# Pairing heads in the transposes of k and q, and a new order on four engines, in a fused attention, expert and feed-forward kernel

**Trace summary.** How to read it: one execution, slowest core, us unless ns; L and a number is a source line. 1 busy time by engine, 2 the same in 40 slices (tenths; PEclk the granted TensorE clock), 3 DMA queues, 4 the chain that set the end, 5 groups by cost and what they waited for, 6 DMA issues and landing times. The chain is left out here.

```text
span 1183.9 us, 22379 instructions
## 1 busy us (share of the span) xinstructions
PE 1174.1 (99%) x7163; PEld 1059.1 (89%) x7163; DVE 978.2 (83%) x1380; ACT 821.1 (69%) x1574; POOL 569.1 (48%) x635
## 2 busy tenths in 40 slices
PE   9999999999999999999999999999999999999998
PEld 7888888878788998999989989899999999999997
DVE  6999999999789999999999998888534887883353
ACT  6999999999766877877778777655434754433343
POOL 7998888888334667666777762311101010000010
PEclk9999999999999999999999999999999999999999
DMA  2244333322123743764465105444237532203353
GB/s 75 62 138 120 107 101 107 90 76 60 32 63 119 256 161 135 267 257 144 161 225 176 55 14 187 118 138 121 74 100 231 172 105 67 81 27 86 114 165 105
DMA packets 101314, 144.83 MB, mean 122 GB/s; under 512 B 32136, under 2 KB 72840, under 8 KB 101200
## 3 DMA queue, kind: packets, MB, share of 16 engines
q1 hardware_dynamic: 94880, 112.96, 31.0%
q0 software_dynamic: 6160, 30.44, 7.8%
q10 hardware_dynamic: 160, 0.00, 0.0%
HBM read 205.83 MB, written 19.34 MB: 190 GB/s over the span
## 5 line engine op out<-in xcount | busy, mean ns | idle before, releaser
L996 ACT CAST w_hi<-w_raw 128x768 fp32r<-128x768 f32 (+1 forms) x294 | 249.7, 930 | 17.4 <-DMA w_raw<-moe_w_in 9.9
L1231 DVE TENSOR_TENSOR w_lo<-w_raw,w_hi 128x1024 fp32r<-128x1024 f32 x85 | 185.4, 2216 | 1.3 <-ACT w_hi L996 1.2
L811 POOL TENSOR_TENSOR w_lo<-w_raw,w_hi 128x1024 fp32r<-128x1024 f32 x41 | 103.0, 2515 | 101.0 <-ACT w_hi L996 101.0
L1239 DVE TENSOR_TENSOR w_lo<-w_raw,w_hi 128x768 fp32r<-128x768 f32 x127 | 134.3, 1119 | 0.0
L1759 POOL DMA_INDIRECT out_rows<-o_sb,out_index x4 | 4.1, 1013 | 266.2 <-DVE y_sb L2108 203.5
L436 ACT ACTIVATE probs<-ps_s,neg_max 112x448 f32<-112x448 f32 x192 | 123.1, 652 | 0.0
L506 DVE TENSOR_REDUCE neg_max<-ps_s 112x2 f32<-112x896 f32 x96 | 104.1, 1085 | 20.5 <-PE ps_s L298 20.4
L936 PE MATMUL ps_y<-w_hi,hT_hi 128*128 128x384 f32 x336 | 116.9, 348 | 0.0
L512 DVE TENSOR_TENSOR pT_lo<-ps_pt,pT_hi 112x448 fp32r<-112x448 f32 x192 | 113.6, 611 | 1.5 <-ACT pT_hi L445 1.3
L937 PE MATMUL ps_y<-w_lo,hT_hi 128*128 128x384 f32 x336 | 113.2, 337 | 0.0
L938 PE MATMUL ps_y<-w_hi,hT_lo 128*128 128x384 f32 x336 | 113.1, 337 | 0.0
(11 more groups left out here) (391 smaller groups left out, 3433.9 us busy)
## 6 DMA issues: line engine op xcount, KB each, us to landing
w_raw<-moe_w_in SPq DMA_DIRECT2D x80, 1536.0 KB
out_raw<-moe_w_out_in SPq DMA_DIRECT2D x63, 384.0 KB, 3.1
in_raw<-moe_w_in_in SPq DMA_DIRECT2D x16, 384.0 KB
raw_odd<-moe_w_in_in SPq DMA_DIRECT2D x16, 384.0 KB
qk_raw<-q_in SPq DMA_DIRECT2D x48, 112.0 KB, 2.0
qk_raw<-k_in SPq DMA_DIRECT2D x48, 112.0 KB, 2.2
v_raw<-v_in SPq DMA_DIRECT2D x48, 112.0 KB, 2.0
x_rows<-x_tok SPq DMA_DIRECT2D x48, 112.0 KB, 2.6
```

The lines of the kernel that those rows point to most:

```text
L811: pool.tensor_tensor(w1_lo[:, c, :], w1_raw[:, c, :], w1_hi[:, c, :].bitcast(F32), ALU.subtract).then_inc(s_w1plo, 1)
L996: act.copy(out[:, c, :], raw[:, c, :]).then_inc(s_hi, 1)
L1231: dve.tensor_tensor(w1_lo[:, c, :], w1_raw[:, c, :], w1_hi[:, c, :].bitcast(F32), ALU.subtract).then_inc(s_w1lo, 1)
L1239: dve.tensor_tensor(w2_lo[:, c, :], w2_raw[:, c, :], w2_hi[:, c, :].bitcast(F32), ALU.subtract).then_inc(s_w2lo, 1)
```

**Old kernel.**

- median of three runs: 1185.88 us (1185.65 to 3640.28)
- span of the profiled execution: 1183.9 us
- busy in the whole span: PE, DVE, ACT, POOL: 99%, 83%, 69%, 48%
- busy from 100 to 200 us: PE, DVE, ACT, POOL: 100.00, 94.15, 96.25, 86.38 us
- granted TensorE clock in that stretch: 1.00
- first matmul of scores: 15.81 us

**Computes.**

```python
# q, k, v: (4, 12, 448, 64); 48 heads (batch x head) in all
q_n, k_n = rmsnorm(q, g_q), rmsnorm(k, g_k)
scores = q_n @ k_n.T / sqrt(64)
attn = exp(scores - max(scores))
attn = attn / (sum(attn) + 1e-9)
x = attn @ v                         # then (B, H, S, D) -> (1792, 768)
x = moe(x, expert_emb, tau, w1, w2)  # 8 experts, top 1, 768 -> 1024 -> 768, relu
out = leaky(x @ w_in) @ w_out        # 768 -> 2048 -> 768
```

**Patch.** Two neighbouring heads share the partitions: a transposed key tile holds head a in one half and head b in the other, and so does the transposed query, which grows from 224 to 448 columns. Keys are no longer laid twice. A step works on four tiles, two of each head of the pair, so a pair takes two steps; its twelve score matmuls stand in one cluster. Keys of a pair are transposed in one step and queries in the next. The orders of TensorE, ScalarE, VectorE and GpSimd are written anew, with values two steps behind and outputs three, and the power for the reciprocal root is taken a step after its sum. Six buffers hold raw q and k where four did; x_tok holds 12 heads where it held 48, and a store waits for the store before it. The first step and the last are changed too: pair 0 is normed on VectorE, and the last two heads' values come together at the end.

```diff
-    LAG = 9
-    EARLY = 2
-    V_LAG = 5
+    RAW = 6
+    DIRECT = 6
...
-        q_n = [sb(f"q_n{u}", [R, T, D]) for u in range(2)]
+        q_n = [sb(f"q_n{u}", [R, T, 2, D]) for u in range(2)]
         k_nn = [sb(f"k_nn{u}", [R, T, 2, D]) for u in range(2)]
         v_hl = [sb(f"v_hl{u}", [R, T, 2, D], F32R) for u in range(2)]
         kT_hi = [sb(f"kT_hi{u}", [P, S], F32R) for u in range(2)]
         kT_lo = [sb(f"kT_lo{u}", [P, S], F32R) for u in range(2)]
-        qT_hi = [sb(f"qT_hi{u}", [P, S // 2], F32R) for u in range(2)]
-        qT_lo = [sb(f"qT_lo{u}", [P, S // 2], F32R) for u in range(2)]
-        neg_max = [sb(f"neg_max{u}", [R, T]) for u in range(2)]
-        sums = [sb(f"sums{u}", [R, T]) for u in range(2)]
+        qT_hi = [sb(f"qT_hi{u}", [P, S], F32R) for u in range(2)]
+        qT_lo = [sb(f"qT_lo{u}", [P, S], F32R) for u in range(2)]
+        neg_max = [sb(f"neg_max{u}", [R, 4]) for u in range(2)]
...
+            for s in range(N + 4):
+                if s + 9 < N:
+                    load_qk(s + 9)
+                if s < N:
+                    load_v(s)
+                if 0 <= s - 4 < N:
+                    store(s - 4)
...
+            def norm_k(m):
+                pool.wait_ge(s_r, 2 * m + 2)
+                if m > 1:
+                    pool.wait_ge(s_trk, m - 1)
                 for a in range(2):
-                    last = pool.tensor_tensor(k_nn[u][:, :, a, :], qk_raw[n % 4][:, 1, :, :], factors(u, 1), ALU.mult)
+                    n = 2 * m + a
+                    last = pool.tensor_tensor(k_nn[m % 2][:, :, a, :], qk_raw[n % RAW][:, 1, :, :], factors(n, 1), ALU.mult)
                 last.then_inc(s_kn, 1)
...
-            for m in range(-4, N + 1):
-                if 0 <= m - 1 < N:
-                    split_v(m - 1, (m - 1) % 2)
-                if 0 <= m + 3 < N:
-                    norm_q(m + 3, (m + 3) % 2)
-                if 0 <= m + 4 < N:
-                    fold_squares(m + 4, (m + 4) % 2)
-                if 0 <= m < N:
-                    guard_sums(m, m % 2)
-                if 0 <= m + 3 < N:
-                    norm_k(m + 3, (m + 3) % 2)
-                if 0 <= m < N:
-                    high_v(m, m % 2)
-                if 0 <= m + 4 < N:
-                    invert_rms(m + 4, (m + 4) % 2)
-                    norm_emb(m + 4, (m + 4) % 2)
-                tables(m)
+            invert_rms(0, 0)
+            invert_rms(1, 1)
+            norm_emb()
+            invert_rms(2, 0)
+            invert_rms(3, 1)
+            invert_rms(4, 0)
+            invert_rms(5, 1)
+            for s in range(N + 2):
+                if 0 <= s - 2 < N:
+                    guard_sums(s - 2)
+                if s + 6 < N:
+                    fold_squares(s + 6, s % 2)
+                if 6 <= s + 5 < N and s > 0:
+                    invert_rms(s + 5, (s + 1) % 2)
+                if s % 2 == 0 and s // 2 + 2 < N // 2:
+                    norm_k(s // 2 + 2)
+                if s % 2 == 1 and (s + 3) // 2 < N // 2:
+                    norm_q((s + 3) // 2)
+                if 0 <= s - 2 < N:
+                    split_v(s - 2, s % 2)
+                if 0 <= s - 1 < N:
+                    high_v(s - 1, (s - 1) % 2)
+                tables(s)
...
-            def scores(n, u, g):
-
-                if n > 0:
-                    pe.wait_ge(s_exp, (n - 1) * T + 2 * g + 2)
-                if g == 0:
-                    pe.wait_ge(s_qlo, n + 1)
-                cols = slice(g * R, (g + 1) * R)
-                for i, (qT, kT) in enumerate(((qT_hi, kT_hi), (qT_hi, kT_lo), (qT_lo, kT_hi))):
-                    for half in range(2):
-                        rows = slice(half * D, (half + 1) * D)
-                        last = pe.matmul(ps_s[0:R, 2 * g + half, 0:S], qT[u][rows, cols], kT[u][rows, :], start=i == 0, stop=i == 2)
-                last.then_inc(s_s, 2)
-
-            def transpose_k(n, u):
-                pe.wait_ge(s_kn, n + 1)
-                if n > 0:
-                    pe.wait_ge(s_qlo, n)
+            def scores(s):
+
+                m, u = s // 2, s // 2 % 2
+                for j in range(2):
+                    if s > 0:
+                        pe.wait_ge(s_exp, 4 * (s - 1) + 2 * j + 2)
+                    if j == 0 and s % 2 == 0:
+                        pe.wait_ge(s_qlo, m + 1)
+                    t = 2 * (s % 2) + j
+                    for i, (qT, kT) in enumerate(((qT_hi, kT_hi), (qT_hi, kT_lo), (qT_lo, kT_hi))):
+                        for a in range(2):
+                            rows = slice(a * D, (a + 1) * D)
+                            last = pe.matmul(ps_s[0:R, 2 * j + a, 0:S], qT[u][rows, t * R:(t + 1) * R], kT[u][rows, :], start=i == 0, stop=i == 2)
+                    last.then_inc(s_s, 2)
...
+            def transpose_q(m, out):
+                pe.wait_ge(s_qn, m + 1)
+                if m > 0:
+                    pe.wait_ge(s_klo, m + 1)
+                for t in range(T):
+                    last = pe.transpose(out[:, t * R:(t + 1) * R], q_n[m % 2][:, t, :, :].rearrange("p a d -> p (a d)"), ident[0:R, 0:R])
...
-            keep_running(pe, 54, ps_ux[:, 0:P], ident)
-            transpose_k(0, 0)
-            keep_running(pe, 8, ps_ux[:, 0:P], ident)
-            transpose_q(0, 0)
-            keep_running(pe, 22, ps_ux[:, 0:P], ident)
...
+            keep_running(pe, 44, ps_pt[:, 0, 0:P], ident)
+            transpose_k(0)
+            transpose_q(0, ps_ux)
+            keep_running(pe, 12, ps_pt[:, 0, 0:P], ident)
+            scores(0)
+            keep_running(pe, 4, ps_pt[:, 0, 0:P], ident)
+            for s in range(N):
+                if s == 0:
+                    transpose_emb()
+                transpose_p(s, 0)
+                transpose_p(s, 1)
+                if s + 1 < N:
+                    scores(s + 1)
+                if s >= 3:
+                    outputs(s - 3)
+                if s == 0:
+                    transpose_k(1)
+                elif s % 2 == 1 and (s + 3) // 2 < N // 2:
+                    transpose_k((s + 3) // 2)
+                elif s % 2 == 0 and s // 2 + 1 < N // 2:
+                    transpose_q(s // 2 + 1, ps_tr)
+                transpose_p(s, 2)
+                transpose_p(s, 3)
+                if s == 0:
+                    transpose_q(1, ps_tr)
+                if s >= 2:
+                    values(s - 2)
+            outputs(N - 3)
+            for n in (N - 2, N - 1):
+                values(n)
+            outputs(N - 2)
+            keep_running(pe, 4, ps_s[:, 3, 0:P], ident)
+            outputs(N - 1)
+            keep_running(pe, 14, ps_s[:, 3, 0:P], ident)
...
+            for s in range(N + 1):
+                if s < N:
+                    exp(s, 0)
+                    exp(s, 1)
+                if s == 1:
+                    copy_k(1)
+                elif s % 2 == 0 and s > 0 and s // 2 + 1 < N // 2:
+                    copy_k(s // 2 + 1)
+                elif s % 2 == 1 and (s + 1) // 2 < N // 2:
+                    copy_q((s + 1) // 2, ps_tr)
+                if s > 0:
+                    split_hi(s - 1, 2)
+                    split_hi(s - 1, 3)
+                if s == 1:
+                    copy_q(1, ps_tr)
+                if s < N:
+                    exp(s, 2)
+                    exp(s, 3)
+                    split_hi(s, 0)
+                    split_hi(s, 1)
+                    if s >= 3:
+                        copy_u(s - 3)
+                    if s == 0:
+                        square(6, 0)
+                    if s + 7 < N:
+                        square(s + 7, (s + 1) % 2)
+            for n in range(N - 3, N):
+                copy_u(n)
...
+            sum_squares(0, 0)
+            sum_squares(1, 1)
+            norm_early(0, (0,))
+            sum_squares(2, 0)
+            prepare()
+            norm_early(0, (1,))
+            sum_squares(3, 1)
+            split_k(0)
+            split_q(0, ps_ux)
+            scale_emb()
+            row_max(0, 0)
+            row_max(0, 1)
+            for s in range(N):
+                if s == 0:
+                    norm_early(1, (2, 3))
+                if s == 0:
+                    sum_squares(4, 0)
+                elif s + 6 < N:
+                    sum_squares(s + 6, s % 2)
+                if s >= 2:
+                    invert_sums(s - 2)
+                split_lo(s, 0)
+                if s + 1 < N:
+                    row_max(s + 1, 0)
+                split_lo(s, 1)
+                if s >= 3:
+                    store_x(s - 3)
+                    batch_logits(s - 3)
+                if s == 0:
+                    sum_squares(5, 1)
+                if s == 1:
+                    place_emb()
+                if s + 1 < N:
+                    row_max(s + 1, 1)
+                if s == 0:
+                    split_k(1)
+                    sum_squares(6, 0)
+                elif s % 2 == 1 and (s + 3) // 2 < N // 2:
+                    split_k((s + 3) // 2)
```

(115 more changed lines are left out.)

333 lines of the change are left out of this document (101 added, 232 removed).

**Outcome.** About level: a run takes 0.41% more time than it did.

The changed kernel took 1189.84 us (median of five runs, 1188.52 to 1190.59), the kernel before 1185.65 us beside it: a ratio of 1.0041 (95% interval 1.0028 to 1.0054). It is slower by 0.4%; forecast were 1171 us. The ratio is of the fast runs, so a run of 3640.28 us of the kernel before isn't in it.

The account below looks back on a forecast made before the run. No engine was slack, but a ring of waits was taken to set each head at 6.15 us: 12 us off, 4 at the start, 2 lost at the end, so 14 off 1185.9; 1171 us, range 1160 to 1182.

Parts of the forecast that it names:

- key transposes: On TensorE, transposes of keys are halved from about 0.55 us per head, so PE loses 0.27 us.
- ScalarE's work: Per head, the halved key copy takes 0.27 us off ScalarE and the merged query copy 0.17 us.
- the first scores: At the kernel's start, the first score matmuls should come some 4 us earlier.
- the ring: In each head: tile 0's low part through maxima, exponentials, copy and high parts to its next high part; 6.2 to 6.3 us.
- a gain of 0.24 us on each of 48 heads: In the attention heads, 6.15 us taken as likeliest instead of 6.39 us, worth 12 us in all.
- The start: In the first steps, scores some 4 us earlier, with the early heads' roots taken back to back.
- the last two heads' values together: At the end of attention, making the values of the last two heads together costs about 2 us.
- The other side: In each head, the ring plus POOL's waits for a square and DVE's for its fold reach 6.5 us, giving 1190 us.

**Why the prediction was wrong.**

**What was right.** Each engine has less to do, by about what was forecast: key transposes fell from 26.3 to 13.3 us in all, ScalarE's work from 96.25 to 91.21 us of 100, which is about 0.4 us a head (forecast: 0.44), and the first scores came 3.7 us earlier (forecast: 4). It was also right that a ring of waits, and no engine's work, would set the length of a turn (the time of one head).

**The main cause.** Work that feeds a later step, VectorE's subtraction and ScalarE's copy of k or q, stands on the ring of waits that sets the turn, ahead of work that the ring needs. The forecast was a gain of 0.24 us on each of 48 heads, 12 us, from turns of 6.15 us. A head took 6.295 us (6.21 and 6.38 in turn) against 6.395 before, so the 40 heads between the first probabilities of step 6 and of step 46 were worth 4 us, and 3 of these went to the logits.

The step that failed is the ring. It was drawn as low part of tile 0, row maxima, two exponentials, copy of k or q, two high parts, two exponentials, high part of the next tile 0. The ring that ruled runs over TensorE: first row maxima, on VectorE a low part, the store and the second maxima (on ScalarE, just as long, two exponentials and the copy), then the subtraction of k or q, two low parts, one transpose, six score matmuls, and the next row maxima; 6.22 us in the timeline. With copy and subtraction both moved behind the high and low parts, the kernel took 1176.7 us instead of 1189.8, and a turn 5.99 to 6.08 us, with waits that lie on the ring as drawn. That 12 to 13 us were lost in an order is shown. With the copy alone moved, which makes the subtraction wait, the kernel took 1226.6 us, with the subtraction alone 1184.7.

The ring's terms added up to 6.15 us without latency and 6.2 to 6.3 with it, and 6.15 was taken. That the measured 6.295 lies at the upper end of the sum is luck: another ring made it, and the one that was summed takes 0.2 to 0.3 us less.

**The other terms.** Not foreseen was what stands on such a ring once in twelve heads: the sum of eleven heads' logits, 0.83 us on VectorE, made two turns 0.93 us longer together, three times; moved to the end of the step it gave 3.2 us back. In the kernel before, the turns around the batch's end gave back what they took (6.60, 6.40, 6.17 us).

The start was forecast as 4 us to gain. The first probabilities were transposed 5.4 us earlier, but at step 6 only 1.2 us were left. TensorE stood still for 3.1 us at 20 us, for the keys of the second pair, whose copy on ScalarE waited behind exponentials, and its granted clock fell to 0.76 and 0.81, between its two levels of 1.2 and 2.4 GHz. Earlier keys and earlier sums of squares, alone and together, moved the time by 1.2 us or less. Filler transposes in TensorE's waits of the first two steps held the clock at 1.00, and 1.9 of the 5.4 us were then left at step 6; the time fell by 1.6 us, with intervals that overlap. So several chains seem to hold the start, and which of them could be shortened together stays open. The Trainium skill, "TensorE: Matmul & The Clock Gate", Part 1, says that the array's clock depends on how busy it has been; by that rule the fillers should hold it, and the trace agrees: 1.00 instead of 0.76.

At the end, the last two heads' values together were forecast to cost 2 us. From the first transposes of step 46 to the outputs of head 47 it took 17.6 us where it had taken 13.2, 4.4 us more. Values two steps and outputs three steps behind leave work over, which is done at the end, when ScalarE and VectorE wait for TensorE (2.8 and 3.5 us at the longest). That this is the whole 4.4 us is argued from the two timelines; the one edit made there, values of head 45 into a free bank and ahead of head 44's outputs, gave only about 1 us.

**The sum.** Against the kernel before: 1.2 us earlier at step 6; 0.8 gained over the next 40 heads (4.0, less 2.8 for three logits' sums, less 0.4 for one long turn of 6.73 us, in which the row maxima began 1.32 us after the first score matmul instead of 0.96; why isn't known); 4.4 lost at the end; 0.7 more until the first matmul of the experts, not explained; 0.9 after it, which is no more than this unchanged part differs from profile to profile (838.1 to 840.1 us). 4.0 us slower, as the two spans say. Against the forecast of 14 us faster, 18 us are missing: 11 in the heads, 3 at the start, 2.4 at the end, 1.6 behind it.

**The other side.** The way named for a slower kernel was the forecast's own ring and waits of GpSimd and VectorE adding to 6.5 us, which gave 1190 us. That number was met, by luck: GpSimd had slack (75.96 of 100 us busy), and turns grew by no such wait. The kernel became slower with shorter turns.

**What to carry to other kernels.**

When several engines with fixed orders hold each other, adding up one ring isn't enough: follow every link of the timeline back from one instruction to its own next turn, and take the longest of the ways. An operation that feeds a later step (here the copy and subtraction of k and q, the logits' sum) belongs behind the ones that the ring needs, on both engines at once; moved on one engine alone it gained 5 us or cost 37, moved on both it gained 13. Work that is deferred by steps is paid for at the end, and here a first step that began 5.4 us earlier kept 1.2 us of it, since the second wasn't ready.

**What the runs showed of the hardware.**

To take the first row maxima on VectorE before the low part of tile 0 cost 21 us (1210.6 for 1189.8), 0.45 us a turn: the low part, which takes 0.53 us up to the next operation, had stood in a wait and cost nothing there; behind the wait it cost most of its length.

TensorE's clock fell without a stop of TensorE as long as the 3.1 us above. With the sums of squares of heads 4 and 5 taken before the first row maxima, TensorE's idle stretches between 14 and 18 us were of 0.58 and 0.85 us (the longest since its work began was 1.42 us, up to 9.62 us), PE was busy 2.54 of 4 us, and the next 4 us show 0.57:

```profile
14.00:18.00 4.00, 2.54 (x26) 1.89 (x26) 4.00 (x8) 2.26 (x7) 2.98 (x3) 1.00 0.01 4
18.00:22.00 4.00, 4.00 (x24) 2.94 (x20) 3.19 (x5) 3.79 (x11) 2.23 (x4) 0.57 0.55 143
```

In that stretch the pairs of score matmuls of step 1 went from 0.37 to 0.58 us. A PE that reads as busy 4.00 of 4 us was then a slow one.

GpSimd was the engine with slack (75.96 of 100 us busy). It can't take the subtraction that stood on the ring: the Trainium skill, "PSUM — Partial Sum Buffer", "The four PSUM rules", says that it has no way to PSUM. No run here shows that.
